# Fused attention, soft-slot MoE and top-1 MoE on one core: token rows written ahead of the weights, gates in a table of their own, first-layer products split on GpSimd and spread in 32-row pieces

## The chip, the cores and the metric

The kernel runs on one core of a Trainium2 chip. The metric is the device time of one execution in microseconds (us), and the number for a kernel is the median of its runs. The profile is one further execution, recorded by the hardware profiler.

## What is computed

Three layers in float32, the output of each the input of the next. The third decides most of the time.

```python
def _attn_ref(x, state):                      # x 8x8x512x64, state 8x8x32x64
    a = softmax(x @ state.T / 8, -1);  xread = a @ state
    a2 = softmax(state @ x.T / 8, -1); sread = a2 @ x
    return concat([xread, sread], axis=2)     # 4608 rows of 512

def _moe_ref(x, phi, w1, w2):                 # 8 experts, 4 slots each
    logits = x @ phi
    d = softmax over tokens; c = softmax over the 32 slots
    slot_input = d.T @ x
    for e in range(E):
        slot_out[e] = np.maximum(slot_input[e] @ w1[e], 0.0) @ w2[e]
    return c @ slot_out

def _moe2_ref(x, w_gate, w_output_gate, w1, w2):
    logits = x @ w_gate
    e_idx = np.argmax(logits, axis=1)
    gate_w = softmax(logits)[row, e_idx]
    eom = sigmoid(x @ w_output_gate)
    for e in range(E):
        mask = e_idx == e
        h = np.maximum(x[mask] @ w1[e], 0.0)
        out[mask] = gate_w[mask, None] * eom[mask, e, None] * (h @ w2[e])
    return out
```

## The kernel before

Each engine runs a program of its own, written out by hand. Its order is the order of the code, and semaphores join the engines. Nothing is scheduled by a tool.

**Weights.** There are 24 units of 2 MB (8 each of w1 and w2 of the second layer and w1 of the third, called `v1`), then 8 units of `v2`. All go through SyncE's queue (SP), in order: `load_w(u)` (L313) waits until TensorE has used the unit that lay in the same slot (`SLOT`), then issues. The wait stands in the queue, so whatever comes later in SP's program waits too. Units 0 to 7 are w1, 8 to 15 w2, 16 to 23 v1. After unit 20, SP waits for the gates (`row_ready` 2), issues 16 DMAs that write `rowbuf` to the table `token_rows` in HBM (L344, L347), and only then loads units 21 to 23 and the v2 units (L357).

**The trick of the third layer.** The second layer's output is `comb @ slot_out`: each token is a mix of 32 slot outputs. So the first matrix product of the third layer is taken on the 32 slots once for each expert (`hidden_weights`, L777, 4 slices of 256 columns on 4 groups of 32 rows of PSUM), and each token's hidden row is its 32 mix weights times that product. To keep float32 accuracy in bf16, both factors are cut into three bf16 parts: `g1, g2, g3` of the product, and `rowbuf` for the mix weights, 80 words for a token (before: word 81 is its gate). The parts of g are laid out for the later products by `spread(ex)`, matmuls of 64 output rows with a 0/1 matrix `pick` (L796 to L805), and copied from PSUM to `gA` and `gB` by ScalarE and, for the last experts (`DVE_FROM`), VectorE (L1013, L1378).

**The split of g.** ScalarE takes g1 (L1001), VectorE the rest (`part_rest`, L1241), ScalarE g2 (L1005), GpSimd g3 (`part_3`, L444).

**The index chain.** On VectorE: the expert of each token (`hot`), the gate, counts of the tokens for each expert and tile of 128 (two matmuls, L811 and L812, then a scan of doublings, L1292 and L1293), the place of each token in the sorted order (`dest`), and two tables of 0 and 1, `tile_hot` (L1343) and `lane_hot` (L1346), and `tile_id` (L1349). `sort_rows` (L818, 34 bf16 matmuls) turns them into the list `sidx` of token numbers. It stands in TensorE's program ahead of `hidden_weights(6)`.

**The tile loop.** 35 tiles of 128 sorted tokens. GpSimd gathers token rows (L468, four ahead) and scatters results (L478); TensorE turns the rows (L851, L852), makes the hidden rows (L862, L863) and multiplies by v2 (L874, float32). Before the first tile TensorE runs 16 transposes into an unused bank (`keep_clock`, L521) and waits until gA and gB are whole. On GpSimd the last two `part_3` stand between the first gathers.

## Time and profile before

| what | us |
|---|---|
| median of 3 runs (lowest, highest) | 513.64 (513.44, 515.71) |
| the profiled execution, its time | 512.83 |
| its span (first to last instruction) | 511.1 |
| TensorE busy in it | 452.8 |
| tile loop, from the first v2 product to the last | 219.8 to 500.4 |

The span has four stretches: attention to about 98 us, the second layer to 162 us, a middle stretch of routing, first products, spreading and sorting to 220 us, and the tile loop. Times of places below are us from the span's start. L-numbers are lines of the kernel before; where the changed kernel is meant, the name is given.

### The profile page before, as it was taken

How to read it: one execution, taken by the hardware profiler on the slowest of the kernel's cores; microseconds unless marked ns; L12 is line 12 of the kernel's file. 1: busy time of each engine (PE TensorE's matmuls, PEld its weight loads, DVE VectorE, ACT ScalarE, POOL GpSimd, SP SyncE). 2: the span in 40 equal slices, each digit the busy share in tenths (PEclk: the TensorE clock that was granted, in tenths of full speed). 3: DMA queues.
4: the chain of work that ended last, by engine and by line, in shares of the span. 5: the costliest groups of instructions: out<-in, count | busy, mean ns of one | idle time of the engine just before them, and what ended most of it. 6: DMA issues, size and time to landing. Idle time of an engine off the chain costs nothing.

```text
span 511.1 us, 10146 instructions
## 1 busy us (share of the span) xinstructions
PE 452.8 (89%) x3556; PEld 252.6 (49%) x3557; DVE 136.3 (27%) x278; ACT 143.9 (28%) x330; POOL 139.6 (27%) x207
## 2 busy tenths in 40 slices
PE   3788886799877949699999999999999999999991
PEld 3466664563415526544554545455454545545440
DVE  1489899830000894210101101010110101101000
ACT  3687764300000454321221212122121212212110
POOL 3153423046000122402323233232323323232110
PEclk9899999889797887999999999999999999999997
DMA  9879536748999979778674010110101011010110
GB/s 254 290 255 381 191 128 224 312 167 330 430 431 426 395 270 392 270 252 271 212 241 159 27 48 24 48 44 27 46 26 47 28 43 43 27 48 21 43 43 2
DMA packets 29378, 88.35 MB, mean 173 GB/s; under 512 B 6142, under 2 KB 15362, under 8 KB 26272
## 3 DMA queue, kind: packets, MB, share of 16 engines
q1 hardware_dynamic: 24304, 77.27, 40.8%
q0 software_dynamic: 3952, 10.33, 5.9%
q8 instruction: 25, 0.41, 0.3%
q10 hardware_dynamic: 1088, 0.26, 0.3%
q14 instruction: 9, 0.07, 0.0%
HBM read 77.61 MB, written 10.59 MB: 173 GB/s over the span
## 4 chain that ended last, share of the span: by engine, by line
PE 76%; DMA 8%; DVE 7%; issue 4%; ACT 2%; POOL 1%; SPq 0%; POOLq 0%; DVEq 0%; ACTq 0%
PE bank L874 48%; DMA arena<-in_moe_w 7%; PE bank L863 3%; PE bank L862 3%; PE bank L777 3%; PE bank L729 3%; PE bank L529 2%; PE bank L540 2%; PE bank L521 1%; DVE rsum L1120 1%; PE bank L557 1%; DVE rmx L1089 1%; DVE z L1093 1%; DVE nbias L1110 1%; PE bank L765 1%
## 5 line engine op out<-in xcount | busy, mean ns | idle before, releaser
L874 PE MATMUL bank<-arena,z 128*128 x560 | 249.2, 598 | 1.4 <-DVE z L1384 0.8
L874 PEld LDWEIGHTS bank<-arena,z 128*128 128x128 f32 x560 | 103.6, 190 | 122.5 <-issue 120.5
L1384 DVE TENSOR_SCALAR z<-bank 128x512 f32<-128x512 f32 x35 | 24.2, 691 | 251.3 <-PE bank L863 251.3
L1051 ACT ACTIVATE z<-bank,tile_gate 128x512 f32<-128x512 f32 x35 | 24.0, 687 | 228.3 <-PE bank L874 228.3
L460 POOL COPY rows_to<-sidx 128x1 int32 (+1 forms) x35 | 6.3, 181 | 152.9 <-ACT z L1051 152.9
L468 POOL DMA_INDIRECT z<-token_rows,rows_from x36 | 37.9, 1054 | 29.0 <-POOL rows_from L460 29.0
L478 POOL DMA_INDIRECT out<-z,rows_to x35 | 35.7, 1019 | 29.8 <-POOL rows_to L460 29.8
L862 PE MATMUL bank<-cT,parts 128*128 128x128 bf16 x280 | 36.4, 219 | 0.5 <-issue 0.5
L863 PE MATMUL bank<-cT,parts 128*128 128x128 bf16 x280 | 36.5, 219 | 0.0
L862 PEld LDWEIGHTS bank<-cT,parts 128*128 x280 | 27.4, 98 | 1.2 <-issue 0.9
L863 PEld LDWEIGHTS bank<-cT,parts 128*128 x280 | 27.4, 98 | 1.0 <-issue 0.5
L777 PE MATMUL bank<-arena,soT 128*32 128x256 f32 x256 | 18.9, 448 | 7.2 <-DMA arena<-in_moe_w 7.2
L444 POOL TENSOR_TENSOR z<-z 128x256 bf16<-128x256 f32 x8 | 6.3, 786 | 69.3 <-ACT z L1005 69.2
L409 POOL TENSOR_TENSOR parts<-z,rrec 128x512 f32<-128x512 f32 x16 | 16.4, 1048 | 24.5 <-DVE rrec L1122 24.5
L1044 ACT ACTIVATE z<-bank 128x512 f32<-128x512 f32 x35 | 20.9, 597 | 3.7 <-PE bank L863 3.7
L920 ACT ACTIVATE arena<-bank 128x512 f32<-128x512 f32 x32 | 17.6, 607 | 8.7 <-PE bank L529 8.7
L274 POOL COPY z<-arena 128x2048 f32<-128x2048 f32 x6 | 11.4, 1892 | 31.7 <-PE bank L529 24.8
L529 PE MATMUL bank<-ident,z 128*128 128x128 f32 x128 | 17.2, 279 | 2.9 <-DVE z L274 1.4
L747 PE MATMUL bank<-arena,z 128*32 128x512 f32 x112 | 13.3, 621 | 4.8 <-DMA arena<-in_moe_w 4.8
L529 PEld LDWEIGHTS bank<-ident,z 128*128 128x128 f32 x128 | 14.5, 142 | 5.7 <-issue 3.1
L777 PEld LDWEIGHTS bank<-arena,soT 128*32 128x32 f32 x256 | 8.6, 126 | 14.9 <-DMA arena<-in_moe_w 7.5
L729 PE MATMUL bank<-arena,z 128*32 128x512 f32 x128 | 15.6, 642 | 0.0
(226 smaller groups left out, 498.4 us busy)
## 6 DMA issues: line engine op xcount, KB each, us to landing
arena<-in_moe_w SPq DMA_DIRECT2D x31, 2048.0 KB, 11.3
arena<-in_x SPq DMA_DIRECT2D x8, 1024.0 KB, 6.3
parts<-in_moe_w SPq DMA_DIRECT2D x1, 2048.0 KB, 8.6
token_rows<-z SPq DMA_DIRECT2D x8, 162.0 KB, 2.2
z<-token_rows,rows_from POOLq DMA_INDIRECT x36, 2.6
out<-z,rows_to POOLq DMA_INDIRECT x35, 2.9
z<-in_state ACTq DMA_DIRECT2D x4, 64.0 KB, 3.0
z<-in_state SPq DMA_DIRECT2D x4, 64.0 KB, 2.7
```

The source lines that it names most:

```text
L468: e.indirect_dma_start(row[q][:, :], None, table, bass.IndirectOffsetOnAxis(ap=rows_from[:, q:q + 1], axis=0), bounds_check=last_row, oob_ ...
L478: e.indirect_dma_start(out, bass.IndirectOffsetOnAxis(ap=rows_to[:, q % 2:q % 2 + 1], axis=0), ysb[q % 2], None, bounds_check=last_row, oo ...
L529: mm = e.transpose(pX[g % 2][:, P * j:P * j + P], xr[:, j, P * g:P * g + P], ident[:, :])
L729: mm = e.matmul(pX[fh][32 * c:32 * c + 32, :], siTm[:, P * u + NS * c:P * u + NS * c + NS], w[:, c, 512 * fh:512 * fh + 512], start=(u == ...
L777: mm = e.matmul(pG[ex % 2][32 * q:32 * q + 32, 0:256], soT[:, c, 0:NS], w[:, c, 256 * q:256 * q + 256], start=(c == 0), stop=(c == CD - 1))
L862: e.matmul(dst, gA[:, bass.ds(ex * F + P * c, P)], cT[p][:, 0:P], start=True, stop=False)
L863: mm = e.matmul(dst, gB[:, bass.ds(ex * F + P * c, P)], cT[p][:, P:2 * P], start=False, stop=True)
L874: mm = e.matmul(pY[p][:, :], hT[p][:, c, :], arena[:, bass.ds(ex * UNIT + 512 * c, 512)], start=(c == 0), stop=(c == CF - 1))
L920: e.activation(xT[k % 2][:, g, :], pX[g % 2][:, :], ACT.Copy).then_inc(xt_copied, 1)
L1044: e.activation(hT[p][:, 0:4, :], bank[2 * p][:, :].rearrange("p (c t) -> p c t", c=4), ACT.Relu)\
L1051: e.activation(ysb[p], pY[p][:, :], ACT.Copy, scale=tile_gate[:, q:q + 1])\
L1384: e.tensor_scalar(hT[p][:, 4:8, :], bank[2 * p + 1][:, :].rearrange("p (c t) -> p c t", c=4), 0.0, None, ALU.max).then_inc(relu_v, 1)
```

## The change

- The token rows (80 words, no gate) are written after unit 11, in 3 DMAs instead of 16, as soon as they are laid. The last wait of SP's program for the gates is gone; units 12 to 23 follow without a break.
- The gates go to a table of their own (`token_gates`, 4608 words) by 3 DMAs on ScalarE's queue, and are gathered by an own indirect DMA for each tile, after the scatter. ScalarE's copy of the gate in the tile loop goes. The gate is one reciprocal of a product instead of a product of two.
- ScalarE copies each g to SBUF in float32 (`copy_g`), and GpSimd makes all three parts, four operations for an expert (`split`).
- `spread` is 32 matmuls of 32 rows by 32 columns and 256 wide, in place of 20 with 64 output columns. `pick` goes. ScalarE can begin to copy after all 32, not after the first 12. VectorE helps with the last expert only (`DVE_FROM`), not the last two.
- The counts and their running sums over tiles come from 35 bf16 matmuls; the scans on VectorE go. Offsets are kept in rows.
- All tables of the index chain are bf16 and laid with the token tile `t` innermost. GpSimd writes the lane numbers out beforehand (`lane_mat`). `sort_rows` so reads its operands `lane_hot[:, :, t]` and `tile_id[:, :, :, t]` with a step of 34 elements, 68 bytes. It stands one expert later, ahead of `hidden_weights(7)`.
- The first four gathers take `sidx` directly; GpSimd's order is two gathers, the last `split`, two gathers, then four gathers of gates.

```diff
-            for u in range(8, 21):
+            for u in range(8, 12):
                 load_w(u)
-            e.wait_ge(row_ready, 2)
-            for b in range(NB):
-                e.dma_start(table[b * (S + NS):b * (S + NS) + S, :].rearrange("(p j) w -> p j w", j=J),
-                            rowbuf[:, J * b:J * b + J, :]).then_inc(table_out, 16)
...
-            for u in range(21, NU):
+            e.wait_ge(row_ready, 1)
+            by_batch = table.rearrange("(b r) w -> b r w", b=NB)
+            e.dma_start(by_batch[:, 0:S, :].rearrange("b (p j) w -> p b (j w)", j=J),
+                        rowbuf[:, 0:NB * J, :].rearrange("p (b j) w -> p b (j w)", b=NB)).then_inc(table_out, 16)
+            for f in range(2):
+                e.dma_start(by_batch[4 * f:4 * f + 4, S:S + NS, :],
+                            rowbuf[:, NB * J + f, :]).then_inc(table_out, 16)
+            for u in range(12, NU):
                 load_w(u)
...
+            def split(ex):
+                hi, mid, lo = gp[ex % 2]
+                e.wait_ge(g_copied, ex + 1)
...
+                e.tensor_copy(hi, rG[ex % 2]).then_inc(g_part, 1)
+                e.tensor_tensor(rG[ex % 2], rG[ex % 2], hi, ALU.subtract).then_inc(g_part, 1)
+                e.tensor_copy(mid, rG[ex % 2]).then_inc(g_part, 1)
+                e.tensor_tensor(lo, rG[ex % 2], mid, ALU.subtract).then_inc(g_split, 1)
...
+                for k, rows in enumerate(((g1, g1, g1, g2), (g2, g2, g3, g3))):
+                    for r in range(4):
+                        for q in range(4):
+                            at = slice(32 * q, 32 * q + 32)
+                            mm = e.matmul(bank[q][32 * r:32 * r + 32, 256 * k:256 * k + 256], identb[at, at],
+                                          rows[r][at, :], start=True, stop=True)
...
+                e.matmul(pT[:, 0:NE * (NT + 1)], upper[:, :], hot_pad, start=True, stop=False, skip_group_check=True)
+                for t in range(NT):
+                    mm = e.matmul(pT[:, NE * (t + 1):NE * (NT + 1)], onesb[:, :],
+                                  hot_bf[:, t, :].unsqueeze(1).to_broadcast([P, NT - t, NE]), start=False,
+                                  stop=(t == NT - 1), skip_group_check=True)
...
-                    mm = e.matmul(pT[:, 0:2 * ST], lane_hot[:, t, :], tile_id[:, t, :, :], start=(t == 0),
+                    mm = e.matmul(pT[:, 0:2 * ST], lane_hot[:, :, t], tile_id[:, :, :, t], start=(t == 0),
...
+            e.tensor_tensor(lane_hot, lane_mat, dlane[:, :].unsqueeze(1).to_broadcast([P, P, NT]), ALU.is_equal)\
+             .then_inc(lane_ready, 1)
...
-DVE_FROM = NE - 2
+DVE_FROM = NE - 1
```

SP's queue, from the unit after `parts` to the v2 loads, before (the names are the tensors; `in_moe_w` stands for every weight tensor):

```order
L313 DMA parts<-in_moe_w 128x4096
L313 DMA arena<-in_moe_w 128x4096 x12
L344 DMA token_rows<-z 128x324
L347 DMA token_rows<-z 32x81
...
L313 DMA arena<-in_moe_w 128x4096 x3
L357 DMA arena<-in_moe_w 128x8x512 x8
```

and the same stretch of the changed kernel:

```order
L322 DMA parts<-in_moe_w 128x4096
L322 DMA arena<-in_moe_w 128x4096 x3
L352 DMA token_rows<-z 128x8x320
L355 DMA token_rows<-z 4x32x80 x2
L322 DMA arena<-in_moe_w 128x4096 x12
L365 DMA arena<-in_moe_w 128x8x512 x8
```

The writes of the table stand 9 weight units earlier.

TensorE in the changed kernel, from the sixth expert's product to the first turned rows (L810 is `hidden_weights`, L827 `spread`, L845 `sort_rows`, L554 `keep_clock`):

```order
169 L810 MATMUL bank<-arena,soT 32x256 x16
170 L827 MATMUL bank<-z,identb 32x256 x32
171 L810 MATMUL bank<-arena,soT 32x256 x16
172 L827 MATMUL bank<-z,identb 32x256 x32
173 L845 MATMUL bank<-z 128x82 x34
174 L810 MATMUL bank<-arena,soT 32x256 x16
175 L827 MATMUL bank<-z,identb 32x256 x64
```

In the kernel before the same 34 matmuls stood ahead of the last two `hidden_weights`, now ahead of the last alone.

GpSimd around the first gathers, before:

```order
L444 TENSOR_TENSOR z<-z 128x256 x6
L452 MEMSET z 128x324
L460 COPY rows_from<-sidx 128x1
L468 DMA z<-token_rows,rows_from 128x81
L460 COPY rows_from<-sidx 128x1
L468 DMA z<-token_rows,rows_from 128x81
L444 TENSOR_TENSOR z<-z 128x256
L460 COPY rows_from<-sidx 128x1
L468 DMA z<-token_rows,rows_from 128x81
L444 TENSOR_TENSOR z<-z 128x256
```

and now (L460 to L466 is one `split`):

```order
L460 CAST z<-z 128x256
L462 TENSOR_TENSOR z<-z 128x256
L464 CAST z<-z 128x256
L466 TENSOR_TENSOR z<-z 128x256
L488 DMA z<-token_rows,sidx 128x80 x2
L460 CAST z<-z 128x256
```

One split of four operations, instead of two parts of one operation, stands among the first gathers, behind the second instead of behind the second and the third.

## Rows read from the trace of the kernel before

**Rows 1.** Page, TensorE busy, and the costliest group: busy, mean ns | idle.

```profile
PE 452.8 (89%) x3556; PEld 252.6 (49%) x3557; DVE 136.3 (27%) x278; ACT 143.9 (28%) x330; POOL 139.6 (27%) x207
L874 PE MATMUL bank<-arena,z 128*128 x560 | 249.2, 598 | 1.4 <-DVE z L1384 0.8
```

**Rows 2.** The chain that ended last: start, us, what.

```profile
127.80 26.51 DMA arena<-in_moe_w
...
182.96 8.89 DMA arena<-in_moe_w
```

**Rows 3.** Timeline of SP: start, us, line, operation.

```profile
174.64 0.33 SPq L344 DMA_DIRECT2D token_rows<-z  x1
...
182.96 2.38 SPq L313 DMA_DIRECT2D arena<-in_moe_w  x3
```

**Rows 4.** Windows: stretch, length, busy of five engines, clock, DMA share, GB/s.

```profile
145.00:150.00 5.00, 3.22 (x36) 0.78 (x32) 0.00 (x0) 0.00 (x0) 0.00 (x0) 1.00 1.02 433
182.00:183.00 1.00, 1.00 (x24) 0.48 (x16) 0.97 (x2) 1.00 (x3) 0.77 (x1) 1.00 0.51 171
184.00:185.00 1.00, 0.65 (x10) 0.38 (x8) 0.93 (x5) 0.29 (x2) 0.00 (x0) 1.00 0.07 16
```

**Rows 5.** Timeline of TensorE: last w2 unit, v1 unit 21, sort, v1 unit 22.

```profile
154.36 1.92 PE L747 MATMUL bank<-arena,z 128*32 128x512 f32 x16 [2.97 <-DMA arena<-in_moe_w]
...
191.89 3.64 PE L777 MATMUL bank<-arena,soT 128*32 128x256 f32 x32 [7.24 <-DMA arena<-in_moe_w]
197.95 1.48 PE L818 MATMUL bank<-z 128*128 128x82 bf16 x34
199.36 1.93 PE L777 MATMUL bank<-arena,soT 128*32 128x256 f32 x32
```

**Rows 6.** Timeline of TensorE: the clock keeper ahead of the tiles and the first turn.

```profile
210.44 1.97 PE L521 MATMUL bank<-ident 128*128 128x128 f32 x16
212.24 0.22 PE L851 MATMUL bank<-identb,z 128*128 128x128 bf16 x1
```

**Rows 7.** Timeline of ScalarE: one expert's copies out of PSUM.

```profile
178.63 2.04 ACT L1013 ACTIVATE parts<-bank 128x512 bf16<-128x512 f32 x4
```

**Rows 8.** Timeline of GpSimd: a cast, third parts (185.41 beside VectorE's tables), gathers.

```profile
115.22 1.09 POOL L427 CAST z<-z 128x1088 bf16<-128x1088 f32 x1
...
171.57 0.67 POOL L444 TENSOR_TENSOR z<-z 128x256 bf16<-128x256 f32 x1 [47.97 <-ACT z L1005]
...
185.41 1.45 POOL L444 TENSOR_TENSOR z<-z 128x256 bf16<-128x256 f32 x1 [2.58 <-ACT z L1005]
...
202.10 1.23 POOL L468 DMA_INDIRECT z<-token_rows,rows_from  x1 [0.94 <-POOL rows_from L460]
204.36 1.03 POOL L468 DMA_INDIRECT z<-token_rows,rows_from  x1 [0.81 <-POOL rows_from L460]
```

**Rows 9.** Timeline of VectorE: the three table steps, and the list at the end.

```profile
184.74 1.60 DVE L1343 TENSOR_TENSOR z<-tau,dtile 128x1394 bf16<-128x1394 f32 x1
186.37 5.04 DVE L1346 TENSOR_TENSOR z<-lane,dlane 128x4352 bf16<-128x4352 bf16 x1
191.34 3.12 DVE L1349 TENSOR_TENSOR z<-z,idf 128x1394 bf16<-128x1394 bf16 x2
...
200.16 0.20 DVE L1369 SCALAR_TENSOR_TENSOR sidx<-z 128x41 int32<-128x41 f32 x1
```

**Rows 10.** Groups of VectorE by shape: busy us, mean ns.

```profile
L274 DVE COPY z<-arena 128x2048 f32<-128x2048 f32 x2 | 2.5, 1226 | 11.7 <-DMA arena<-in_x 9.5 <-PE bank L529 2.1
```

**Rows 11.** Lines L708 and L680, weight loads: ns min/median/max, first and last start.

```profile
L708 PEld LDWEIGHTS bank<-foldn,z x8: 309/329/332, 110.2 to 111.8; 128*128 128x128 f32 x8
L680 PEld LDWEIGHTS bank<-ident,z x4: 140/142/222, 105.4 to 106.0; 128*128 128x128 f32 x4
```

**Rows 12.** Timeline of TensorE: 32-by-32 tiles, then a stepped stationary operand.

```profile
106.41 0.85 PE L689 MATMUL bank<-z 32*32 32x64 f32 x64
...
110.18 2.03 PE L708 MATMUL bank<-foldn,z 128*128 128x32 f32 x8
```

More of the change, by code:

```diff
@@ L794, in spread @@
[L794 to L805 removed]
+                    e.wait_ge(g_ready_a, out_by_act(ex))
```

364 lines of the change are left out of this document (162 added, 202 removed).

## The prediction, made before the changed kernel was run

> **What bounds the kernel now.** I read the page first. TensorE is busy 89% of the span, and 249.2 us of it are the v2 products of the tile loop [rows 1]. The change touches nothing on TensorE in that loop, so the loop's 281 us stay, and the question is only when its first tile starts: its first turned row is at 212.24 [rows 6]. Then the chain of waits: besides TensorE it holds two long pieces of DMA, 26.5 us in the second layer and 8.9 us at 183 [rows 2]. The windows show why. From 120 to 176 the weight stream runs at full share (433 GB/s in one such stretch), and TensorE waits 2.97 us for the last w2 unit, which lands at 154.36 [rows 4, 5]. Then SP stands at the wait for the gates until 174.64, writes the table until 182.96, and only there issues units 21 to 23 [rows 3]. The share falls to 0.51 and at 184 to 0.07 [rows 4]. Unit 21 lands at 191.89, TensorE having stood 7.24 us; sort, list, gathers and the last spreads follow in a row from there [rows 5, 6]. Two units of w2 or v1 land 4.9 us apart when the stream is full (2.1 MB at 433 GB/s is 4.84).
>
> **SP's queue: the hole is closed and the writes move into the full stream.** The table is 4608 x 320 bytes, 1.475 MB. Before, it moved at 171 GB/s for a share of 0.51 [rows 4], so at full share 171/0.51 = 335 GB/s: 4.4 us; if it went like weights, 1.475/433 = 3.4 us. I take 4.3; the ends for the range are 3.4 and 5.1. It now stands after unit 11, at about 122, when the stream is full and TensorE's w2 phase waits for data. So the last w2 unit lands at 154.36 + 4.3 = 158.7, and everything behind it on TensorE, the gates and the counts too, moves by the same 4.3 us. In return the stream has no hole: unit 22 lands seven units after the last w2 unit, at 154.36 + 7 x 4.9 + 4.3 = 193.0, unit 23 at 197.9, v2's first at about 203. The 13 DMA issues saved on SP hide nothing now. Should u22 and u23 bound the stage alone, the gain is there; I now look for what is later.
>
> **First products, counts, index chain.** The first product ended at 170.1 and so ends at 174.4. The counts are 35 bf16 matmuls of 5040 columns in all, at 2.4 columns a ns 2.1 us; with a little for issue I take 2.4, on the path, until 176.9. Second product 1.9, to 178.8. VectorE's chain loses its scans: from the count to `dest` and the tile number 12 small operations of 0.17 to 0.44 us, 3.7 us in all, to 180.6, where before it took from 174.5 to 184.2. That gain is hidden: the sort stands behind unit 22 in any case.
>
> **Tables on VectorE.** Before, 1.60 + 5.04 + 3.12 = 9.8 us, about 1.15 ns an element [rows 9]. Now every operand is two bytes wide and contiguous along its innermost axis, which none of these was. The nearest row above one element a cycle is a copy, 2048 in 1.226 us, 0.6 ns each [rows 10]; 8534 elements at that rate are 5.1 us. I take 5.1 and keep 9.8 for the range. The Trainium skill (VectorE: DVE Perf Modes, The perf-mode tier table) says that a `tensor_tensor` of 16-bit operands with step 1 runs at twice the rate. By it the three tables would take about 4.9 us.
>
> **The split on GpSimd.** A cast of 256 columns, by 1.09 us for 1088, is about 0.33; a subtraction 0.67 [rows 8]. Two of each and three hand-overs: 2.2 us an expert, where ScalarE, VectorE and GpSimd shared 1.5 us. Beside it the loop over experts is one spread (0.6), four copies (2.04, [rows 7]) and two hand-overs: 2.9 us. So the split is hidden, except while VectorE makes tables: a third part on GpSimd at 185.41 took 1.45 instead of 0.67, because it began only when VectorE's L1343 ended, and L1346 took 0.4 more [rows 8, 9]. The two shut each other out for whole operations. The third expert's split falls on `lane_hot` and `tile_id` and ends near 188.2 in place of 185.2: 3.0 us on the path. Then every 2.9 us a spread: the sixth (`spread(5)`) from 197.0 to 197.6. This is 1.6 later than unit 22 alone would allow (193.0 + 1.9 + 0.6, and hand-overs).
>
> **Spread.** 32 matmuls on tiles of 32 by 32. The same sort of tiles ran 64 in 0.85 us, 13 ns apart [rows 12], though each has 64 columns of float32, which is as much streaming as 256 of bf16. So 0.4 to 0.9 us, taken 0.6. If they ran one after another it would be 32 x 0.107 = 3.4; the row of 64 in 0.85 speaks against it.
>
> **The sort.** 34 matmuls took 1.48 us, 44 ns each [rows 5], with operands contiguous. Now the stationary operand (128 columns) and the moving one (82) are both read with a step of 68 bytes. The trace has one such read: L708 takes its stationary operand with a step of 16 bytes, and its weight load lasts 329 ns against 142 of L680, at the same full clock [rows 11]; 8 matmuls take 2.03 us, 254 ns each [rows 12], so 2.0 ns a column. At that rate the weight load bounds the sort at 34 x 0.254 = 8.6 us. If weight loads of bf16 are spared, the moving operand is left, 82 columns at no less than 1.8 ns: 5.1 us. If nothing is paid for the step, 1.5. I take 6.8, between the two that carry the price, since the only row with a step carries it fully. All of it is on the path: TensorE does nothing else then, the last product stands behind it, and so do the list and the gathers. The Trainium skill (SBUF — State Buffer, Door 1: The DMA port swizzle) says that SBUF has lines of 16 bytes, and that accesses which go to a new line each time pay a penalty. The 329 ns agree with it, and it speaks against this layout; by it the sort is dearer than 1.5 us, but it gives no figure.
>
> **The end of the stage.** Sort 197.6 to 204.4; the list 0.9 later, as before (199.4 to 200.36, [rows 9]): 205.3. First gather, without the copy of the row numbers: 0.94 + 1.03, second 0.81 + 1.03 [rows 8]: 209.1. The last product ended long before (206.4), so split(7) runs behind the gathers: 211.4. Last spread 0.7: 212.1. Then the clock keeper, 1.97 us, and its hand-overs, 2.15 from the last spread to the first turn as before [rows 6]; it hides the last four copies (1.3). First turn at 214.2, against 212.24: **2.0 us later**. The rows of the first tiles have landed by then (2.6 us after their gather), and v2's first unit at 203 to 206 is in time.
>
> **The tile loop.** GpSimd now issues three indirect DMAs a tile, each 0.8 + 1.03 and two of them with 0.2 for row numbers: 5.9 us of a tile's 8.0 (281 us for 35), hidden. The gathers of gates end about 217; the first is needed at 229. ScalarE loses 0.2 us a tile, hidden too. The gates' small DMAs on ScalarE's queue (1.5 us of issue) stand ahead of its copy of the second product, which is not there yet. After the last product nothing changes.
>
> **Sum.** The closed hole, the 4.3 of the writes, the 3.0 of GpSimd's wait and the 5.3 more of the sort are all in the times above; together the stage ends 2.0 us later. Profiled execution 512.83 + 2.0 = 514.8; the median lies 0.8 above the profiled one: **515.6 us**. That is 0.4%, and a measurement of this kernel can tell about 0.5% (2.6 us) from no change.
>
> **Rivals.**
> (a) *The step costs nothing in the sort* (1.5 us). For it: these are bf16 loads, L708's are float32. Sort until 199.1, list 200.0, second gather 203.8, split 206.1, last spread 206.8, first turn 208.9: 3.3 us earlier, **510.3**. The hole is then what decides.
> (b) *Slower: VectorE's tables stay at one element a cycle.* Then `lane_hot` and `tile_id` hold GpSimd until 191.9 instead of 188.2, each later split and spread moves by 3.7, and the sort begins at 201.3: **519.3**. It decides from about 6 us of tables on. For it: all rows of VectorE with two inputs show one element a cycle, bf16 results too [rows 9]. Against it: none of them had only two-byte operands.
> (c) *The writes ride along free.* Writes to HBM beside reads, so the w2 phase is not delayed; all moves 4.3 earlier: **511.3**. Against it: the share of the DMA engines is 1.0 there [rows 4].
>
> **How the numbers follow.** Forecast 0.52, with 513.9 to 517.4 by the sort's ends and 0.9 more either way by the writes; (a) 0.24, with 1.5 either way; (b) 0.14; (c) 0.10. The range takes all but the ends of (a) and (b): 509.5 to 519.5. Faster by over 0.5% (below 511.1): most of (a), half of (c), 0.24. Slower (above 516.2): a third of the forecast and nearly all of (b), 0.32. Within: 0.44.
>
> **What would show it.** In the changed kernel's profile: the last w2 unit consumed near 158.7 and no window under a share of 0.9 between 120 and 205; the first count at about 174.4; each table's duration, `lane_hot` near 2.6 or near 5; casts and subtractions on GpSimd over 1 us only beside them; the 34 sort matmuls in 5 to 9 us, their weight loads over 200 ns; the first turn near 214; tiles of 8.0 us as before. I am wrong if the sort takes under 3 us, if the w2 phase is not later, or if the tile loop's period changes.

## The result, and the profile after

The changed kernel is slower: 522.51 us, median of 4 runs (521.82 to 524.74), against 514.55 for the kernel before in the same set (513.44 to 515.71). The ratio is 1.0173, 95% interval 1.0143 to 1.0202, some 8 us. The prediction had 515.6 and a range that ended at 519.5. The profiled execution took 522.82 us with a span of 521.0, against 512.83 and 511.1.

The page of the changed kernel, TensorE's busy time and the groups that answer to [rows 1], with the two groups of indirect DMAs that gather for a tile in the loop:

```profile
PE 456.8 (88%) x3683; PEld 254.4 (49%) x3684; DVE 124.0 (24%) x245; ACT 140.1 (27%) x289; POOL 194.2 (37%) x266
L901 PE MATMUL bank<-arena,z 128*128 x560 | 249.2, 598 | 0.8 <-DVE z L1367 0.8
L488 POOL DMA_INDIRECT z<-token_rows,rows_from x32 | 32.8, 1025 | 25.6 <-POOL rows_from L479 25.6
L483 POOL DMA_INDIRECT tile_gate<-token_gates,rows_from x32 | 33.3, 1042 | 9.8 <-issue 9.8
```

The v2 products are the same 249.2 us. From the first of them to the end of the last it is 280.6 us before (219.81 to 500.43) and 280.0 after (227.41 to 507.40). So the loss of 9.9 us of span lies ahead of the loop, where the first v2 product starts 7.6 us later, and behind it, where 2.9 us are lost. The head, on SP and TensorE (to hold beside [rows 3] and [rows 5]):

```profile
123.23 0.39 SPq L352 DMA_DIRECT2D token_rows<-z  x1
123.66 8.13 SPq L355 DMA_DIRECT2D token_rows<-z  x2
131.83 49.48 SPq L322 DMA_DIRECT2D arena<-in_moe_w  x12
```

```profile
158.45 1.92 PE L780 MATMUL bank<-arena,z 128*32 128x512 f32 x16 [1.28 <-DMA arena<-in_moe_w]
...
199.29 5.19 PE L845 MATMUL bank<-z 128*128 128x82 bf16 x34
204.40 3.64 PE L810 MATMUL bank<-arena,soT 128*32 128x256 f32 x32
...
211.59 0.66 PE L827 MATMUL bank<-z,identb 32*32 32x256 bf16 x32 [3.09 <-ACT parts L1036]
212.72 3.09 PE L554 MATMUL bank<-ident 128*128 128x128 f32 x16 [0.47 <-issue]
216.40 0.22 PE L878 MATMUL bank<-identb,z 128*128 128x128 bf16 x1 [0.59 <-ACT parts L1036]
216.45 0.22 PE L879 MATMUL bank<-identb,z 128*128 128x128 bf16 x1
220.56 0.29 PE L878 MATMUL bank<-identb,z 128*128 128x128 bf16 x1 [3.89 <-ACT cT L1062]
```

SP spends 8.5 us on three issues of token rows, and its next unit goes out at 131.83. The last w2 unit is consumed from 158.45 on; SP's wait for the gates is gone. The last product starts at 204.40, where the forecast had the end of the sort, though two errors cancel on the way there (see below). Then comes what was not: the second turn starts 4.2 us behind the first (0.84 in the kernel before). ScalarE's timeline shows whom TensorE waited for:

```profile
209.38 2.06 ACT L1036 ACTIVATE parts<-bank 128x512 bf16<-128x512 f32 x4 [0.88 <-PE bank L827]
215.01 1.08 ACT L1036 ACTIVATE parts<-bank 128x512 bf16<-128x512 f32 x2 [3.56 <-remote]
220.12 0.38 ACT L1062 ACTIVATE cT<-bank 128x256 bf16<-128x256 bf16 x1 [4.03 <-remote]
```

"remote" is how the profile writes that it found no releaser in time. ScalarE waits here for a completion count of TensorE, the step of a semaphore by which TensorE says that a matmul is done. The last spread ended at 212.25 and its count arrived at 214.98, 2.7 us late; the first turned rows ended at 216.67 and theirs arrived at 220.10, 3.4 late. One more, at 208.50, was 0.86 late. All of TensorE's other 281 counts came within 0.11 us. GpSimd, in the same stretch:

```profile
211.39 1.03 POOL L488 DMA_INDIRECT z<-token_rows,sidx  x1
212.72 1.00 POOL L488 DMA_INDIRECT z<-token_rows,sidx  x1 [0.30 <-issue]
214.02 0.99 POOL L483 DMA_INDIRECT tile_gate<-token_gates,sidx  x1 [0.30 <-issue]
215.32 0.99 POOL L483 DMA_INDIRECT tile_gate<-token_gates,sidx  x1 [0.30 <-issue]
216.62 0.99 POOL L483 DMA_INDIRECT tile_gate<-token_gates,sidx  x1 [0.30 <-issue]
217.91 1.00 POOL L483 DMA_INDIRECT tile_gate<-token_gates,sidx  x1 [0.31 <-issue]
```

The tail is read from the last scatter. Before, it is issued at 502.34 and the span ends at 511.1; after (the row below) at 509.31 and 521.0. From its end it is 7.8 us before and 10.7 after.

```profile
509.31 0.98 POOL L505 DMA_INDIRECT out<-z,rows_to  x1 [0.82 <-POOL rows_to L479]
```

What ends last there is GpSimd's closing drain (the instruction DRAIN at the end of its program), 5.88 us before and 8.81 after. GpSimd has issued 71 indirect DMAs in the one and 107 in the other (36 more, for the gates), which makes 0.083 and 0.082 us for each.

So the span's 9.9 us are: 4.1 by which the last w2 unit is late, 3.5 more between it and the first v2 product (65.45 us before, 68.96 after), 2.9 in the tail, less 0.6 in the loop. Two theories were put against each other. **The parts pay one by one**: early rows 4 to 5 us, drain 2.9, late counts 3.4. **Rival**: one of these is chance, or something else in the change (strided sort, split on GpSimd) sets the time, and the costs seen only lie beside it.

### The profile page after: what moved, and what is told of

Its sections match the earlier page's. It is cut to its first block, busy times and chain, and to the rows that moved or that the text cites. A ratio compares the mean times of both kernels' runs of the same rounds, so it can differ in the third digit from the quotient of the medians.

```text
span 521.0 us, 10353 instructions
## 1 busy us (share of the span) xinstructions
PE 456.8 (88%) x3683; PEld 254.4 (49%) x3684; DVE 124.0 (24%) x245; ACT 140.1 (27%) x289; POOL 194.2 (37%) x266
## 4 chain that ended last, share of the span: by engine, by line
PE 70%; DVE 8%; DMA 5%; POOL 5%; issue 3%; SPq 3%; ACT 3%; another core or an unknown queue 1%; ACTq 0%; POOLq 0%; DVEq 0%
PE bank L901 47%; DMA arena<-in_moe_w 4%; PE bank L889 3%; PE bank L890 3%; PE bank L562 3%; PE bank L810 2%; SPq L355 2%; PE bank L573 1%; DVE rsum L1145 1%; PE bank L554 1%; PE bank L590 1%; DVE rmx L1114 1%; PE bank L845 1%; POOL z L440 1%
## 5 line engine op out<-in xcount | busy, mean ns | idle before, releaser
L901 PE MATMUL bank<-arena,z 128*128 x560 | 249.2, 598 | 0.8 <-DVE z L1367 0.8
L488 POOL DMA_INDIRECT z<-token_rows,rows_from x32 | 32.8, 1025 | 25.6 <-POOL rows_from L479 25.6
L483 POOL DMA_INDIRECT tile_gate<-token_gates,rows_from x32 | 33.3, 1042 | 9.8 <-issue 9.8
L562 PE MATMUL bank<-ident,z 128*128 128x128 f32 x128 | 20.1, 311 | 2.1 <-DVE z L275 1.4
L810 PE MATMUL bank<-arena,soT 128*32 128x256 f32 x256 | 21.7, 497 | 0.0
L780 PE MATMUL bank<-arena,z 128*32 128x512 f32 x112 | 15.6, 701 | 7.0 <-DMA arena<-in_moe_w 7.0
L460 POOL CAST z<-z 128x256 bf16<-128x256 f32 x8 | 5.6, 699 | 37.5 <-ACT z L1030 37.4
L562 PEld LDWEIGHTS bank<-ident,z 128*128 128x128 f32 x128 | 16.9, 161 | 4.9 <-issue 2.1
L1036 ACT ACTIVATE parts<-bank 128x512 bf16<-128x512 f32 x30 | 15.5, 604 | 10.0 <-PE bank L827 6.3
```

The lines of the kernel that those rows point to most:

```text
L483: e.indirect_dma_start(tile_gate[:, q:q + 1], None, gates, bass.IndirectOffsetOnAxis(ap=rows, axis=0), bounds_check=last_row, oob_is_err=F ...
L488: e.indirect_dma_start(row[q], None, table, bass.IndirectOffsetOnAxis(ap=rows, axis=0), bounds_check=last_row, oob_is_err=False).then_inc( ...
L562: mm = e.transpose(pX[g % 2][:, P * j:P * j + P], xr[:, j, P * g:P * g + P], ident[:, :])
L810: mm = e.matmul(pG[ex % 2][32 * q:32 * q + 32, 0:256], soT[:, c, 0:NS], w[:, c, 256 * q:256 * q + 256], start=(c == 0), stop=(c == CD - 1))
L901: mm = e.matmul(pY[p][:, :], hT[p][:, c, :], arena[:, bass.ds(ex * UNIT + 512 * c, 512)], start=(c == 0), stop=(c == CF - 1))
```

## Experiments

Ratios are against the kernel before on the same chip, with their 95% interval. "Last w2 unit" is the start of TensorE's work behind its last wait for the hidden product's units; "way to the loop" is from there to the first v2 product. Kernels named a are edits of the changed kernel, b of the kernel before, c combine.

**The hole closed by itself** (b_units_first).

```diff
-            for u in range(8, 21):
+            for u in range(8, NU):
                 load_w(u)
             e.wait_ge(row_ready, 2)
             ... sixteen table writes ...
-            for u in range(21, NU):
-                load_w(u)
```

> The kernel before, with the last three w2 units issued ahead of the sixteen table writes instead of behind them. Theory (the hole in the stream of w2 units stood at the wait for the gates, and closing it was the gain that the change bought with its early token rows): the last unit lands near 158 us of the span instead of 189.8, the gate products no longer wait for it, and the first spread of the last expert moves from about 201 to 195 us; the rest of the chain to the first turned rows stays, so the time falls by 3 to 6 us, to 509 to 512. Rival (the path from the counts over the index tables to the sort sets the start of the tile loop by itself, whatever the units do): the time stays within 1 us of the kernel before.

Ratio 0.9964 (0.9933 to 0.9995): 1.8 us, and in the profiled execution the way to the loop is shorter by 0.5. The wait changed its place:

```profile
183.83 3.07 SPq L344 DMA_DIRECT2D token_rows<-z  x1
186.94 4.30 SPq L347 DMA_DIRECT2D token_rows<-z  x1
```

```profile
201.07 0.19 POOL L458 COPY rows_from<-sidx 128x1 int32<-128x1 int32 x1 [1.19 <-DMA token_rows<-z]
202.20 1.24 POOL L466 DMA_INDIRECT z<-token_rows,rows_from  x1 [0.94 <-POOL rows_from L458]
```

The writes now stand in a full queue, and the first gather waits for them until 201.07 and starts at 202.20, where it was 202.10. The forecast 3 to 6 us did not come: the hole was worth next to nothing, because something else was due at the same time. In this run TensorE also stands 5.89 us ahead of the sort, until 196.01, for VectorE's last table.

**The drain** (b_dummy).

```diff
+                e.indirect_dma_start(spare[:, q, :], None, table,
+                                     bass.IndirectOffsetOnAxis(ap=rows_from[:, q:q + 1], axis=0),
+                                     ...).then_inc(spare_in[q], 16)
```

> The kernel before, with a second gather of each tile's rows into a place that nothing reads, on GpSimd, so that 107 indirect DMAs are issued in place of 71. Theory (GpSimd's closing drain takes 0.082 us for each indirect DMA issued: 5.88 us at 71 and 8.81 us at 107 in the two profiled executions): the tail from the last scatter to the end of the span grows by 2.9 us, the loop's period stays at 280 us in all, and the time rises by 3 us. Rival (the longer tail comes from something else in the change, such as the smaller gate transfers of 4 bytes): tail unchanged, time within 1 us of before.

The tail is 10.7 us and the drain 8.81, as the theory had it; the loop takes 280.1 us (before 280.6), so 36 more gathers are hidden there. The ratio, 1.0142 (1.0056 to 1.0228), is larger than the tail explains: the doubled gathers also stand ahead of GpSimd's last third parts, and the first v2 product starts at 228.08 instead of 219.81. Of the forecast, the tail is shown and the total was missed, since four of the extra gathers are not hidden.

**Gate gathers of the first tiles moved** (a_gates_late).

```diff
             gather(t + 4, q)
+                if first and isinstance(t, int) and t == 0:
+                    e.wait_ge(gates_out, 16 * 3)
+                    for k in range(4):
+                        gather_gate(k, sidx[:, k:k + 1])
```

> The changed kernel, with the gate gathers of the first four tiles issued after the first turned rows instead of right behind the row gathers. Theory (TensorE's completion counts reach the other engines late, by 2.7 and 3.4 us, while GpSimd issues indirect DMAs one behind the other with gaps of 0.3 us): the count of the first turned rows, 3.4 us late in the changed kernel, comes within 0.3 us; the count of the last spread, at 212 to 215 us, stays late; the first product of the tile loop moves from 227.4 to about 224 us and the time falls by 3 us, to 519.5. Rival (it is the v2 weight transfer, issued at 211.8 us, or the half clock of TensorE there that makes the count late): both lags stay, the time stays within 1 us of 522.5.

Ratio 1.0112 (1.0079 to 1.0144), against 1.0173: 3.1 us back. The way to the loop is 65.14 us instead of 68.96. ScalarE:

```profile
215.21 1.08 ACT L1038 ACTIVATE parts<-bank 128x512 bf16<-128x512 f32 x2 [2.88 <-remote]
217.57 0.38 ACT L1064 ACTIVATE cT<-bank 128x256 bf16<-128x256 bf16 x1 [1.28 <-PE bank L881]
...
226.10 0.60 ACT L1070 ACTIVATE z<-bank 128x512 f32<-128x512 f32 x1 [2.54 <-remote]
```

The first turned rows are in time. The count of the last spread is still 2.1 us late, beside the row gathers, and a count that had been in time (224.04, arrived 226.08) is late now, beside the gate gathers at 220.0 to 224.9. The lateness went with the gathers.

**Copies between the gathers** (a_copies).

```diff
-                gather_row(t, sidx[:, t:t + 1])
+                numbers(rows_from[:, t:t + 1], t, from_copied, t + 1)
+                gather_row(t, rows_from[:, t:t + 1])
```

> The changed kernel, with the row numbers of the first four row gathers copied on GpSimd first and each gather waiting for its copy, as the kernel before does, instead of read from the sorted list directly. Theory (back-to-back issue on GpSimd delays TensorE's counts): the gathers stand 0.8 us apart, lags at 212 to 215 us shrink to under 1 us, the last spread's count arrives near 213 us, and although the gathers end later by 2 us the time falls by 0 to 2 us. Rival (the lag belongs to the number of indirect DMAs in flight and not to their spacing): lags stay at 2.7 and 3.4 us, and the time rises by up to 1 us from the copies.

Ratio 1.0107 (1.0036 to 1.0178). The last spread's count is 1.6 us late instead of 2.7, the one ahead of it 1.2 instead of 0.9, and that of the first turned rows 0.9 instead of 3.4. Neither expectation holds in full: with more room between the gathers two lags of three are smaller, but they don't end, and the gathers themselves are later. The interval is too wide to tell more.

**The weights held back** (a_v2_held: SP waits for the first two turns ahead of the third v2 transfer).

```diff
+                if ex == 2:
+                    e.wait_ge(c_psum, 2)
```

> The changed kernel, with the third v2 transfer (2 MB, issued at 211.8 us of the span) held back until the first two tiles' rows are turned. Theory (GpSimd's indirect DMAs one behind the other make TensorE's counts late, whatever the weights do): the lags of 2.7 and 3.4 us stay and the time stays within 1 us of 522.5. Rival (the weight transfer is what makes the counts late): both lags fall under 0.3 us and the time falls by 3 to 5 us.

Ratio 1.0185 (1.0146 to 1.0224), and both waits stand as they were:

```profile
214.57 1.08 ACT L1038 ACTIVATE parts<-bank 128x512 bf16<-128x512 f32 x2 [3.59 <-remote]
219.57 0.39 ACT L1064 ACTIVATE cT<-bank 128x256 bf16<-128x256 bf16 x1 [3.92 <-remote]
```

The counts are 2.8 and 3.3 us late, and while the second is awaited almost nothing moves (from 216 to 218 us: length, busy of five engines, clock, DMA share, GB/s):

```profile
216.00:218.00 2.00, 0.23 (x2) 0.06 (x2) 0.00 (x0) 0.00 (x0) 1.41 (x2) 0.99 0.01 0
```

The weight transfer isn't the cause.

**Direct gathers in the kernel before** (b_direct), and **with the row buffers moved as well** (b_rows_z2).

```diff
-                numbers(rows_from[:, q:q + 1], t, from_copied)
+                if not first:
+                    numbers(rows_from[:, q:q + 1], t, from_copied, t - 3)
```

> The kernel before, with the first four gathers reading the row numbers out of the sorted list, as the changed kernel does, instead of from copies. Theory (TensorE's completion counts become late beside indirect DMAs issued one behind the other without a GpSimd operation between): the first two gathers stand 0.3 us apart, and the counts of TensorE that fall at 202 to 213 us come 0.5 us late or more, where they came within 0.07; the first product of the tile loop moves by less than 1 us, because two copies of 0.75 us fall away and the lag takes their place. Rival (the half clock of TensorE in the changed kernel, which this kernel does not have there, makes the counts late): no count is late by more than 0.11 us, and the first product comes 1.5 to 2 us earlier, at about 218 us; time 511.

> The kernel before with direct gathers, and with the four row buffers where the changed kernel has them, in the memory from which the token rows were written. One look, at the lag of TensorE's counts beside the gathers. Theory (the place of the gathers' destination decides the lag): counts at 203 to 213 us late by 0.8 to 3 us, as in the changed kernel. Rival (the cause lies elsewhere in the changed kernel, such as the spread by 32-row pieces or the gate words still in flight): every lag under 0.15 us, as with direct gathers alone.

b_direct: ratio 0.9979 (0.9951 to 1.0006). Its first two gathers stand 0.31 us apart and no count is late by more than 0.10, so the theory fell; but the first v2 product came at 219.78, not at the rival's 218. In b_rows_z2 (511.06 us, a single run) the count of a spread at 202.67 has no record, and neither has one at 208.85; nobody waited for it beyond its time, and of the recorded ones the worst is 0.15. So neither the direct gathers nor the place of their buffers makes the counts late. The lag isn't tied to the changed kernel alone, though: it showed at 1.0 us in c_pool_direct and 0.5 in c_act_table and c_units_direct below.

**Token rows written after unit 20** (a_table_late), and **with one gather a tile** (a_one_gather, c_one_late has both).

```diff
-            for u in range(8, 12):
+            for u in range(8, 21):
```

```diff
+                e.dma_start(by_batch[:, j:S:J, GATE_W:GATE_W + 1]..., gate[...]).then_inc(gates_out, 16)
...
-                    gather_gate(q, rows_from[:, q:q + 1])
...
+                e.activation(tile_gate[:, q:q + 1], row[q][:, GATE_W:GATE_W + 1], ACT.Copy)...
```

> The changed kernel, with the three writes of the token rows issued after w2 unit 20 instead of after unit 11. Theory (the early writes push every later unit back by 2.9 us, and the products of the last w2 units, the routing weights and so the whole chain to the tile loop stand behind them): the last unit of the hidden products lands near 155.5 us of the span instead of 158.5, the first product of the tile loop comes 2.5 to 3 us earlier, and the time falls by 2 to 3 us, to about 520. Rival (the writes then delay units 21 to 23, which the last gate products need): these products wait, and the time stays within 1 us of 522.5.

> The changed kernel, with the token rows written early as they are there but 81 words wide, and the gates written over their last word later, from SyncE behind the last w2 unit; each tile has one gather again (71 indirect DMAs instead of 107) and ScalarE copies the gate out of the row, as the kernel before does. Theory (36 of the indirect DMAs cost 2.9 us in the closing drain and the back-to-back gate gathers 3.4 us before the first product of the tile loop): tail from the last indirect DMA 7.8 us instead of 10.7, first turned rows without a late count, time 6 to 7 us below the changed kernel, 515.5 to 516.5. Rival (the four row gathers alone make TensorE's counts late, and the 4,352 gate words of 4 bytes each hold up the transfers around them): the counts stay late and the time falls by the drain alone or less, 519.5 or more.

> The one-gather kernel with the writes of the token rows after w2 unit 20 as well. Theory (the two costs stand in series and add): 2.5 us below the one-gather kernel, 513 to 514, within 1 us of the kernel before. Rival (writes after unit 20 collide with the gate words behind unit 23, so that the first row gather waits for them): no better than the one-gather kernel.

a_table_late is the worst of all: 1.0556 (1.0508 to 1.0605). Its last w2 unit came at 155.81, 2.6 us earlier than in the changed kernel, as expected. Then:

```profile
159.30 18.08 SPq L355 DMA_DIRECT2D token_rows<-z  x2
177.42 29.74 SPq L322 DMA_DIRECT2D arena<-in_moe_w  x3
```

```profile
192.01 3.81 POOL L450 COPY z<-lane 128x4352 bf16<-128x4352 bf16 x1 [65.23 <-DMA token_rows<-z]
```

The issue itself waited 18 us, as nine units were queued ahead of it, and the lane numbers, which are laid out in the memory that the rows leave, could be copied only at 192.01 instead of 138.77. Neither theory had that. With memory laid out as it is in the changed kernel, the tables need the early writes. c_one_late has the same wait and 1.0296 (1.0262 to 1.0331).

a_one_gather: 1.0079 (1.005 to 1.0107), 0.92% below the changed kernel, 4.8 us, where 6 to 7 were expected. Its tail is 7.8 us, and its way to the loop 65.45 instead of 68.96; the first turn's count is in time and the last spread's 2.1 us late. Its last w2 unit, however, came at 162.12, later than in the changed kernel. In the profiled execution this took back all that was gained ahead of the loop (first v2 product at 227.57, changed kernel 227.41), and only the tail's 2.9 us are left of it.

**The early rows alone** (b_early: the kernel before, which writes its rows once more, early).

```diff
-            for u in range(8, 21):
+            for u in range(8, 12):
                 load_w(u)
+            e.wait_ge(row_ready, 2)
+            ... three transfers of the token rows ...
+            for u in range(12, 21):
+                load_w(u)
```

> The kernel before, with the token rows written once more, early, as three transfers behind w2 unit 11 on SyncE's queue, as the changed kernel writes them; the sixteen later writes stay. Theory (the early writes of 1.4 MB push the units behind them back by 4 to 5 us, which is what brings the changed kernel's sixteenth unit from 155 to between 158 and 162 us, and all that follows stands behind that unit): the last wait for the hidden products' units ends near 159 to 160 us, the tile loop's first product starts 4 to 5 us later, at 224, and the time is 517 to 518.5, a ratio of 1.008 to 1.010. Rival (the shift belongs to something else in the changed kernel, or is taken up again in the 8.9 us wait for the last units): the wait ends under 156.5 us, or ends late and the time stays within 1 us of the kernel before.

Ratio 1.010 (1.0063 to 1.0138), 5.1 us, as the theory had it, with an interval from 3.2 to 7.1. TensorE:

```profile
160.90 3.53 PE L758 MATMUL bank<-arena,z 128*32 128x512 f32 x16 [2.96 <-DMA arena<-in_moe_w]
```

The profiled execution is the slowest of the four: its first v2 product comes at 227.64, 7.8 us late and not at 224. 6.5 of these stand at the last w2 unit.

Over all profiled executions the last w2 unit starts at 158.29 to 162.12 in the seven kernels with early rows (mean 160.2) and at 153.82 to 156.69 in the twelve without (mean 155.1). The groups don't overlap: 5.1 us.

**The rows on another queue**: on ScalarE's, in the kernel before (c_act_table); on GpSimd's (c_pool_direct, and c_pool_rows from a_one_gather).

```diff
-            (sixteen writes in SP's program)
+            e.dma_start(by_batch[:, 0:S, :]..., rowbuf[:, 0:NB * J, :]...).then_inc(table_out, 16)
+            for f in range(2):
+                e.dma_start(by_batch[4 * f:4 * f + 4, S:S + NS, :], rowbuf[:, NB * J + f, :])...
```

> The kernel before, with all w2 units issued ahead of the table writes, and these writes made as three transfers on ScalarE's queue as soon as the gates are ready, instead of sixteen on SyncE's. Theory (closing the hole alone gained nothing because the writes, queued behind the units, landed at 200.8 us of the span and held the first gather to 202.2; on a queue of their own they land near 186): ScalarE is busy some 2 us longer near 176, the writes land before the sort ends, the first gather starts at 196 to 198 us, the tile loop's first product at 214 to 216 instead of 219.8, and the time is 508 to 510. Rival (the path over counts, tables and sort, with the gate products of the last three units between, was just as late there): the first gather stays at 201 to 202 and the time within 1 us of the kernel before.

> The kernel before, with all w2 units issued ahead, the token rows written as three transfers from GpSimd's own queue as soon as the gates are in them, and the first four gathers reading the sorted list directly. Theory (the issue of a transfer from ScalarE stood 12.6 us behind the units on SyncE's queue, as on SyncE itself; GpSimd's queue, which the gathers use, does not stand behind them): GpSimd is busy 3 to 10 us with the three issues, the rows land by 192 us, the first gather starts at 196 to 199 us instead of 202, and the time is 507 to 511. Rival (the busy GpSimd holds up the third parts of the gate products' split by more than it saves): the first gather at 202 or later and the time 513 or more.

> The one-gather kernel, with the token rows written from GpSimd's queue once the sixteenth w2 unit's product is done, instead of from SyncE's after unit 11. Theory (the early write on SyncE's queue is what brings that product from 155 to 158 to 162 us; behind it the last eight units have slack): its last wait ends at 155 us again, the rows land before 175 us, the tile loop's first product starts 4 to 6 us earlier than in the one-gather kernel (221.5 to 223.5), and the time is 511 to 514. Rival (the last units, delayed by the rows, then hold up the products behind them): no gain over the one-gather kernel, 516 or more.

c_act_table, 1.0243 (1.0196 to 1.029). ScalarE's queue has no weights in it, and yet:

```profile
176.72 13.71 ACTq L1019 DMA_DIRECT2D token_rows<-z  x2
190.48 2.06 ACT L1003 ACTIVATE parts<-bank 128x512 bf16<-128x512 f32 x4 [14.53 <-issue]
```

Of the two small transfers behind the large one the first takes 1.1 us to issue and the second 12.6, and ScalarE stands meanwhile; the time rose by 2.4% where a gain was forecast. The expectation for c_pool_direct puts this down to the units on SP's queue. That is not shown: in the changed kernel the three small writes of the gates are issued on ScalarE's queue at 177 us, with SP's queue just as full, in 2.2 us together. That the small transfer waited for the large one ahead of it on its own queue fits both, and was not tested. On GpSimd's queue the three issues take 2.6 us:

```profile
177.80 1.14 POOL L439 DMA_DIRECT2D token_rows<-z  x1 [2.22 <-DVE z L1280]
178.93 1.44 POOL L442 DMA_DIRECT2D token_rows<-z  x2
```

But c_pool_direct is at 0.9978 (0.995 to 1.0005), and its first gather at 203.5: with the rows out of the way, the gather waits for the sort, and the sort for VectorE's counts and tables, which end at 198.7. That is what had been due beside the hole, and it agrees with TensorE's wait for the tables in the first experiment. The forecast first gather at 196 to 199 was missed, and the interval includes no change at all. In c_pool_rows (1.025, 1.021 to 1.0289, where 511 to 514 us were forecast) the last w2 unit is at 155.64 again; the rows, issued at 158.55, land at 182, and the copy of the lanes waits for them as in a_table_late.

**The layout of the tables alone** (a_flat).

```diff
-                    mm = e.matmul(pT[:, 0:2 * ST], lane_hot[:, :, t], tile_id[:, :, :, t], ...
+                    mm = e.matmul(pT[:, 0:2 * ST], lane_hot[:, t, :], tile_id[:, t, :, :], ...
```

> The changed kernel, with the tables' layout alone taken back (tile and lane innermost, the lane numbers broadcast and not laid out). Theory (the sort by strided operands takes 5.2 us for 34 matmuls, 153 ns each, on the path to the last spread; the tables have 12 us of slack): VectorE's tables take some 9 us instead of 5.6 and end at 191, the sort takes 1.5 us, everything behind it comes 3.7 us earlier, and the time falls by 3 to 4 us, to 518.5 to 519.5. Rival (the slow table operations delay the third split on GpSimd by more, or the counts come late all the same, since the gathers start with the sort): the time stays within 1 us of 522.5.

Ratio 1.0287 (1.0246 to 1.0327): 5.8 us *slower* than the changed kernel, where a gain of 3 to 4 was forecast. The sort's matmuls took 2.0 us, with a stop of 3.8 between the 13th and the 14th that no row explains (c_best below stops at the same place, for 0.8):

```profile
210.13 1.36 PE L843 MATMUL bank<-z 128*128 128x82 bf16 x21 [3.77 <-issue]
```

The rest of the loss is on GpSimd, beside a table operation that takes VectorE 5.15 us instead of 2.88. The two table operations, in the changed kernel and here, and GpSimd's work here:

```profile
182.29 2.88 DVE L1330 TENSOR_TENSOR z<-z,dlane 128x4352 bf16<-128x4352 bf16 x1
185.33 5.15 DVE L1327 TENSOR_TENSOR z<-lane,dlane 128x4352 bf16<-128x4352 bf16 x1
```

```profile
185.88 4.85 POOL L458 CAST z<-z 128x256 bf16<-128x256 f32 x1
190.82 1.91 POOL L460 TENSOR_TENSOR z<-z 128x256 f32<-128x256 f32 x1
192.79 1.66 POOL L462 CAST z<-z 128x256 bf16<-128x256 f32 x1
```

The same cast takes 0.40 us alone, and 2.59 beside the faster table operation of the changed kernel. Counted from the last w2 unit, the third expert's spread starts 4.2 us later than in the changed kernel (34.6 us behind the unit against 30.4). The rival had the mechanism, not the time. But the stop hides what the sort gains: without it the flat layout would lose these 4.2 us and win 3.2, so by this trace the two layouts are about 1 us apart. Of the 6.8 us more of profiled span, 3.8 are the stop and 2.3 the last w2 unit, which came later. That a flat layout is dearer by itself is therefore not shown.

**Early rows, second gather and layout taken back together** (c_best: as a_one_gather and a_flat, with the rows, gates in them, written behind unit 23).

> The changed kernel with three of its parts taken back: all w2 units issued ahead and the token rows, gates in them, written behind these as three transfers; one gather for each tile; tables with the tile and lane innermost, as in the kernel before. Kept are the counts on TensorE, the split on GpSimd and the spread by 32-row pieces. Theory (these three cost the changed kernel 4 us before the sixteenth unit's product, 2.9 us in the closing drain with the late counts on top, and 3.7 us in the sort): that product's wait ends near 155 us, the sort takes 1.5 us, the rows land near 199 and the first gather follows at 200, the last spread ends by 207 to 209, the tile loop's first product starts at 215 to 217.5, and the time is 507 to 510, below both kernels. Rival (the split on GpSimd and the spread, not the table's parts, set the last spread, as late as before, and the slow table operations on VectorE shut GpSimd out for longer): the first product at 219 or later and the time 512 or more.

Ratio 1.0011 (0.9979 to 1.0043), the rival's time. Last w2 unit at 153.82, tail 7.8 us, and a way to the loop of 67.5 us against 65.45. The split is shut out until 189.1, as in a_flat, and two counts are late, by 2.2 and 2.3 us:

```profile
206.30 2.06 ACT L1022 ACTIVATE parts<-bank 128x512 bf16<-128x512 f32 x4 [2.10 <-remote]
212.11 1.09 ACT L1022 ACTIVATE parts<-bank 128x512 bf16<-128x512 f32 x2 [3.75 <-remote]
```

So the loss is gone with these parts, but nothing is gained by what was kept; the forecast 507 to 510 us were missed.

**A version below both kernels** (c_units_direct: b_units_first with b_direct).

> The kernel before, with the last three w2 units ahead of the table writes and the first four gathers reading the sorted list directly. Theory (both small gains, 0.36% and 0.2%, stand in series, since the copies lie behind the landing of the rows): ratio 0.993 to 0.997, time 510.5 to 511.5, below both kernels. Rival (the gathers wait for the rows at 200.8 us, and the last spread, not the gathers, sets the first turned rows): no better than the kernel with the units first, 0.996 to 0.998.

511.26 us, ratio 0.9953 (0.9925 to 0.998), 12 runs, as the theory had it. 2.4 us below the kernel before and 2.2% below the changed one.

## Why the prediction was wrong

- **Writes in the full stream**: right in mechanism, the term too small. It took 4.3 us, "the ends for the range are 3.4 and 5.1". The last w2 unit at 158.45 hit the forecast 158.7 to 0.25 us, but the hit says little: VectorE was 1.25 us behind the kernel before already at 93 us, ahead of the changed writes, and among the kernels with early rows the unit's time is spread over 4 us. The means give 5.1, b_early's ratio 5.1: the upper end.
- **Closed hole**: the prediction gave it no term of its own but let the last units bound the stage beside other things, which was right; b_units_first and c_pool_direct show how little it was worth (0.4%, and 0.2% that is not clear of noise).
- **Counts, index chain**: first product until 174.36 (174.4), second until 178.68 (178.8), tile number at 181.1 (180.6). Right.
- **Tables**: 0.87 + 2.88 + 1.80 = 5.55 us against 5.1. Rival (b) fell. The Trainium skill (VectorE: DVE Perf Modes, The perf-mode tier table) gave an estimate of half the time, 4.9, and the trace agrees to 0.7 us.
- **Split on GpSimd**: the third ended at 188.78, forecast 188.2, by the same exclusion. a_flat, whose tables take 10.5 us, shows what rival (b) would have been: its mechanism, its place and nearly its price (3.7 there, 4.2 up to the third spread).
- **Sort**: 5.19 us, 153 ns a matmul, the lower end of the range; weight loads 141 ns, where the contiguous ones took 98. The step has a price, as the rule of the Trainium skill (SBUF — State Buffer, Door 1: The DMA port swizzle) has it, though not that of L708. The range's lower end rests on 1.8 ns a column, which no row of the kernel before shows; 153 ns for 82 columns are 1.9. From one matmul to the next it is 147 ns both at a granted clock of 1.00 (198 to 200 us) and at 0.50 (202 to 204), where the contiguous sort has 39 at 1.00 (kernel before) and 68 at 0.50 (b_units_first). Its end, 204.4, is the forecast's to the tenth by luck: it took 1.6 us less than forecast and began 1.7 later. Of these, 0.6 stand at the third split. Another 1.2 are half clock: the product behind the third spread took 3.64 us instead of 1.93, after TensorE had stood 2.82 us for the split (rows below). Rival (a) fell in the changed kernel.

```profile
188.83 0.66 PE L827 MATMUL bank<-z,identb 32*32 32x256 bf16 x32 [2.82 <-POOL z L466]
189.42 3.64 PE L810 MATMUL bank<-arena,soT 128*32 128x256 f32 x32
```

- **The end of the stage: the step that failed.** "the clock keeper, 1.97 us, and its hand-overs, 2.15 from the last spread to the first turn as before". The last spread was at 212.25, forecast 212.1. Then the first turn waited for the last four copies, forecast as hidden, because the count of the last spread was 2.7 us late: ScalarE's ended at 216.09, and the turn came at 216.40 instead of 214.2. The clock keeper would have allowed 215.8, since it ran 3.09 us at half clock: TensorE had stood 3.09 us ahead of the last spread, and in the window 212 to 214 the granted clock is 0.50 ([rows 6] has 1.97 us, at 1.00). So the late count set the turn, and half clock alone would have made it 1.6 us late. The prediction has no half clock in this stage. Then the first turned rows' count was 3.4 us late. From the last spread to the first v2 product it is 15.2 us, and 9.3 before. (The 2.15 is itself 0.4 too long: in the kernel before the last spread's matmuls end at 210.51, 1.73 ahead of the first turn.) The prediction took every hand-over there as it was before, and named nothing that GpSimd's gathers could do to another engine.
- **The tile loop**: right, 280.0 us against 280.6. The forecast "hidden" holds for each tile.
- **"After the last product nothing changes": failed.** 2.9 us, the drain. The profile before had the 7.8 us behind the last scatter, but with 71 DMAs only, and no row that told a fixed tail from one that grows.

Against a forecast of 2.0 us more span, 9.9 came. The 7.9 that the prediction lacked are 2.2 at the first turn (late count, and half clock close behind it), 3.4 behind it (late count), and 2.9 in the drain, less 0.6 in the loop. The drain is shown by b_dummy and a_one_gather, the 3.4 by a_gates_late; that the 2.2 belong to the late count is read from the trace alone.

**What stays open** is why a count comes late. Shown: in the changed kernel and its variants counts are late by more than 0.3 us only beside GpSimd's indirect DMAs, they moved with them (a_gates_late), and they stay when the weights are held (a_v2_held). Excluded as sufficient: the spacing of 0.3 us (b_direct), the place of the buffers (b_rows_z2), half clock (a_gates_late's first turn, at 0.50, is in time), the gate words and the early rows (c_best has neither). A gather beside it is not enough either: of the changed kernel's counts four fall inside the issue of an indirect DMA, and three are late, but of the kernel before seven do and none is late. In the changed kernel's loop none falls inside one, so the loop tells nothing. Not tried: the spread in 32-row pieces apart from the split on GpSimd, which c_best kept together.

## What to carry to other kernels

Before closing a hole on a queue, list everything that falls due at its end; here the row writes, the index chain and the last units came within 2 us of each other, and closing one gained 0.4%. A transfer moved into a stream that is already full costs its whole time where the stream is waited for, and one more indirect DMA a tile is paid again at the end even where the loop hides it. Where two engines shut each other out, look for the worth of a faster operation on the other engine: here the faster tables spared the split on GpSimd 4.2 us, while VectorE itself had 12 us of slack.

## What the runs showed of the hardware that was not expected

- GpSimd's closing drain grows with its DMAs: 5.88 us for 71, 8.81 for 107, 6.12 for 74 (c_pool_direct, whose three extra ones carry the whole table): about 0.08 us each, whatever their size.
- A small transfer issued on ScalarE's queue behind a large one of 1.3 MB, while weights filled SP's queue, took 12.6 us to issue (c_act_table); on GpSimd's queue it took 0.7 us. Whether it waited for the large one or for the weights is open.
- TensorE's completion counts arrived up to 3.4 us late while GpSimd issued indirect DMAs; the changed kernel's other 281 came within 0.11 us.
- Matmuls with both operands at a step of 68 bytes ran at 153 ns for 82 columns of bf16, weight loads at 141; contiguous, 44 and 98. With the step, full and half clock gave the same 147 ns from one to the next; contiguous it was 39 and 68.
